# Marking half of the row one-hots on GpSimd in the inversion of the routing

**Profiler page.** How to read it: one execution, slowest core, us unless ns; L and a number is a source line. 1 busy time by engine, 2 the same in 40 slices (tenths; PEclk the granted TensorE clock), 3 DMA queues, 4 the chain that set the end, 5 groups by cost and what they waited for, 6 DMA issues and landing times.

```text
span 2210.0 us, 37642 instructions
## 1 busy us (share of the span) xinstructions
PE 2051.5 (93%) x11012; PEld 1688.2 (76%) x11012; DVE 1646.6 (75%) x3538; ACT 971.2 (44%) x1655; POOL 1318.1 (60%) x1554
## 2 busy tenths in 40 slices
PE   7999999999999894699999999988399999999996
PEld 5888888888888653588888888877378888888896
DVE  3888888888888659677777777766577777777785
ACT  2111111111111060376676667666266566566674
POOL 1999999999999630436666667554313333333342
PEclk8999999999999995699999999999799999999998
DMA  3111111111111144111111111112701111111110
GB/s 105 46 50 50 50 50 50 50 50 51 51 51 51 61 192 135 36 27 42 42 42 42 43 42 41 36 33 29 211 20 43 45 47 44 45 48 42 35 42 18
DMA packets 96260, 120.85 MB, mean 55 GB/s; under 512 B 14942, under 2 KB 83682, under 8 KB 95362
## 3 DMA queue, kind: packets, MB, share of 16 engines
q1 hardware_dynamic: 75330, 81.72, 12.6%
q0 software_dynamic: 18624, 36.51, 6.1%
q10 hardware_dynamic: 2176, 1.07, 0.2%
HBM read 82.42 MB, written 38.71 MB: 55 GB/s over the span
## 4 chain that ended last, share of the span: by engine, by line
PE 50%; DVE 2%; ACT 2%; issue 2%; SPq 1%; DMA 0%; POOL 0%; ACTq 0%; DVEq 0%; POOLq 0%
PE bank L1204 8%; PE bank L1206 8%; PE bank L1205 8%; PE bank L1539 7%; PE bank L1541 7%; PE bank L1540 7%; PE bank L1242 2%; PE bank L1199 1%; SPq L1156 1%; PE bank L1534 1%; PE bank L1576 1%; DVE w2s L1679 1%; ACT ht L1615 1%; ACT w2s L1604 1%; DVE w2s L1363 0%
## 5 line engine op out<-in xcount | busy, mean ns | idle before, releaser
L1522 POOL DMA_INDIRECT out<-orow,xg_b x194 | 194.9, 1005 | 423.5 <-DVE orow L1688 371.9
L1357 DVE SCALAR_TENSOR_TENSOR ht<-bank,ht 128x512 fp32r<-128x512 f32 x388 | 266.9, 689 | 171.5 <-ACT ht L1294 166.1
L1667 DVE SCALAR_TENSOR_TENSOR ht<-bank,ht 128x512 fp32r<-128x512 f32 x388 | 259.1, 685 | 150.1 <-ACT ht L1615 143.9
L1615 ACT ACTIVATE ht<-bank 128x512 fp32r<-128x512 f32 x388 | 229.0, 599 | 216.0 <-PE bank L1541 216.0
L1177 POOL DMA_INDIRECT regions<-srow,place_a x194 | 193.0, 995 | 205.4 <-DVE place_a L1448 160.3
L1294 ACT ACTIVATE ht<-bank 128x512 fp32r<-128x512 f32 x388 | 230.9, 596 | 185.1 <-PE bank L1206 181.7
L1167 POOL DMA_INDIRECT xg_a<-token_rows,pick x194 | 220.6, 1137 | 148.9 <-issue 148.6
L344 ACT ACTIVATE uparts<-us 128x540 fp32r<-128x540 f32 x64 | 41.9, 654 | 589.1 <-PE bank L373 482.5
L436 DVE TENSOR_TENSOR tmp<-bank,consts 90x512 f32<-90x512 f32 (+1 forms) x320 | 197.6, 618 | 50.0 <-POOL yb L520 37.0
L519 POOL TENSOR_TENSOR side<-tmp 90x256 f32<-90x256 f32 (+1 forms) x320 | 212.6, 665 | 17.6 <-DVE tmp L438 13.0
L520 POOL TENSOR_TENSOR side<-tmp 90x256 f32<-90x256 f32 (+1 forms) x320 | 212.5, 664 | 0.0
(11 more groups left out here) (235 smaller groups left out, 5394.8 us busy)
## 6 DMA issues: line engine op xcount, KB each, us to landing
us<-xc SPq DMA_DIRECT2D x64, 180.0 KB, 2.5
vs<-vc SPq DMA_DIRECT2D x64, 180.0 KB, 2.3
xe<-xc SPq DMA_DIRECT2D x64, 180.0 KB, 2.3
xg_b<-regions SPq DMA_DIRECT2D x41, 260.0 KB, 2.8
token_rows<-big SPq DMA_DIRECT2D x3, 2580.0 KB, 8.2
w_parts<-w1a SPq DMA_DIRECT2D x8, 512.0 KB, 6.9
w_whole<-w2a SPq DMA_DIRECT2D x8, 512.0 KB, 7.9
w_next<-w1b SPq DMA_DIRECT2D x8, 512.0 KB, 10.2
```

Of the source, the lines that this page charges most:

```text
L1357: V.scalar_tensor_tensor(ht[:, 1, cols], bank[:, g % 4, :], 0.0, ht[:, 0, cols].bitcast(F32), ALU.max, ALU.subtract).then_inc(hid_lo, 1)
L1615: nc.scalar.activation(ht[:, 0, 512 * g:512 * g + 512], bank[:, g % 4, :], ACT.Relu).then_inc(hid_hi, 1)
L1667: V.scalar_tensor_tensor(ht[:, 1, cols], bank[:, g % 4, :], 0.0, ht[:, 0, cols].bitcast(F32), ALU.max, ALU.subtract).then_inc(hid_lo, 1)
```

**Starting point.**

- median of three runs: 2211.37 us (2210.76 to 2214.62)
- the profiled execution's own time: 2211.84 us
- its span in the trace: 2210.0 us
- busy in the span: PE / DVE / ACT / POOL: 2051.5 / 1646.6 / 971.2 / 1318.1 us
- the loop: VectorE's first and last start: 850.64 and 895.25 us
- busy from 851 to 900 us: PE / DVE / ACT / POOL: 32.12 / 48.16 / 0.00 / 0.00 us

**Task.**

```python
def _moe_ref(x, w_gate, w1, w2):
    logits = x @ w_gate                       # 22912 x 8
    expert_idx = np.argmax(logits, axis=1)
    ...                                       # gate_w: softmax weight of the chosen expert
    for e in range(E):
        mask = expert_idx == e
        xe = x[mask]
        h = np.maximum(xe @ w1[e], 0.0)
        ye = h @ w2[e]
        out[mask] = gate_w[mask, None] * ye
```

**Patch.** GpSimd multiplies the last three pairs of columns of each step by the mark, in one operation, as soon as VectorE's row one-hots of the step are there; VectorE multiplies the first three. TensorE waits for GpSimd's part before the seventh matmul of a step. VectorE waits for GpSimd's operation of two steps earlier before it writes a buffer again.

```diff
+    row_hot, marked = sem("c_row_hot"), sem("c_marked")
...
+    HALF = GROUPS // 2                       # GROUPS is 6, SIDE 2, COLS 12
+
+    def of_columns(a, cols, k):
+        n = (cols.stop - cols.start) // SIDE
+        return a[:, cols].rearrange("p (g u) -> p g u", u=SIDE).unsqueeze(2).broadcast_to([P, n, k, SIDE])
...
         def _(pool):
...
+            pool.wait_ge(tables_in, 16)
+            for m in range(STEPS):
+                cols = slice(m * COLS + HALF * SIDE, (m + 1) * COLS)
+                wait(pool, used, m - 1)
+                pool.wait_ge(row_hot, m + 1)
+                nc.gpsimd.tensor_tensor(row_mark[m % 2][:, HALF:GROUPS, :, :], row_one[m % 2][:, HALF:GROUPS, :, :],
+                                        of_columns(mark, cols, P), ALU.mult).then_inc(marked, 1)
...
                 pe.wait_ge(hot, m + 1)
                 for u in range(COLS):
+                    if u == HALF * SIDE:
+                        pe.wait_ge(marked, m + 1)
                     mm = pe.matmul(bank[:, 2, 0:Q], row_mark[m % 2][:, u // SIDE, :, u % SIDE],
...
                 wait(dve, used, m - 1)
                 wait(dve, hot, m - 1)
+                wait(dve, marked, m - 1)
                 V.tensor_tensor(row_one[m % 2][:, :, :, :], numbers(P), of_columns(row_b, cols, P),
-                                ALU.is_equal).then_inc(chain, 1)
-                done[0] += 1
+                                ALU.is_equal).then_inc(row_hot, 1)
                 V.tensor_tensor(tile_one[m % 2][:, :, :, :], numbers(Q), of_columns(tile_b, cols, Q), ALU.is_equal)
-                dve.wait_ge(chain, done[0])
-                V.tensor_tensor(row_mark[m % 2][:, :, :, :], row_one[m % 2][:, :, :, :], of_columns(mark, cols, P),
+                dve.wait_ge(row_hot, m + 1)
+                V.tensor_tensor(row_mark[m % 2][:, 0:HALF, :, :], row_one[m % 2][:, 0:HALF, :, :],
+                                of_columns(mark, slice(m * COLS, m * COLS + HALF * SIDE), P),
                                 ALU.mult).then_inc(hot, 1)
```

More of the change, by code:

```diff
@@ L953, in numbers @@
                 return number[:, 0:k, :].unsqueeze(1).broadcast_to([P, GROUPS, k, SIDE])
-            def of_columns(a, cols, k):
-                return a[:, cols].rearrange("p (g u) -> p g u", u=SIDE).unsqueeze(2).broadcast_to([P, GROUPS, k, SIDE])
             dve.wait_ge(tables_in, 16)
```

**Outcome.** New time over old: 1.0056, so slower.

The changed kernel takes 2225.06 us (median of 4 runs, 2223.95 to 2227.82) against 2211.49 us before (4 runs): 1.0056 times, with a 95% interval of 1.0044 to 1.0068. It is slower by 13.6 us.

The account below looks back on a forecast made before the run. The prediction took VectorE to bound the loop, with GpSimd's time adding to it: 1.37 us x 15 = 20.6 us more, about 1 us back at the end, so 2211.4 + 19.6 = 2231 us, between 2218 and 2241 us.

Parts of the forecast that it names:

- VectorE bounds the loop, and the loop stands fully in the span: Loop of fifteen steps: VectorE runs three operations without gap, 3.03 us a step, 45 us in all; nothing gathered before its end.
- 0.43 us a step comes off VectorE: VectorE's marking in each loop step: the change takes half of its 0.87 us away, about 0.43 us.
- The two engines' times add instead of overlapping: Each loop step: VectorE's 2.60 us and GpSimd's 1.82 us add to about 4.4 us instead of 3.03.
- GpSimd's operation of 768 elements costs 1.82 us: GpSimd's share of each loop step: near 1.82 us, from 0.957 us for 360 elements and 2.36 us for 1024.
- About 1 us back at the end, since only six matmuls would follow the last mark: End of the loop: six matmuls instead of twelve follow the last mark, giving back about 1 us.
- The other side, a gain of 6.5 us by overlap: Loop: GpSimd's 1.82 us hides behind VectorE, saving 6.5 us, to about 2205 us; chance 0.07 of over 0.2% faster.

**Why the prediction was right, and which term was off.**

The main cause of the 13.6 us is that GpSimd's reads of SBUF and VectorE's operations with two operands in SBUF exclude one another. In each of the loop's 15 steps VectorE is relieved of 0.40 us and held up for 1.27 us: its half of the marks, 0.56 us without GpSimd, takes 1.82 us, and the step 3.90 us instead of 3.03. Fifteen times 0.87 us is 13.1 us.

- **VectorE bounds the loop, and the loop stands fully in the span: right.** Over both kernels VectorE has no gap in the loop, TensorE waits for it in every step, and the finished bank is copied out of PSUM 12.15 us later in a span that is 12.2 us longer.
- **0.43 us a step comes off VectorE: right but for 0.03 us.** With both halves left on VectorE in two operations a half takes 0.47 us from start to start, so 0.40 of the 0.87 us comes off; the kernel took 2213.19 us so, which can't be told from the time before.
- **The two engines' times add instead of overlapping: right, and shown.** The same GpSimd operation on scratch tensors that nobody else uses, beside VectorE's unchanged work, raised the step by 1.27 us to 4.30 us and the kernel to 2231.93 us, so shared data is not needed. With VectorE's marks moved to PSUM the operation ran through GpSimd's in 0.94 us, the next one with two SBUF operands was stretched instead, from 0.95 to 1.35 us, and the kernel took 2218.76 us. With GpSimd only filling SBUF, nothing was stretched and the step stayed 3.03 us. The Trainium skill, page "SBUF — State Buffer", section "Who interferes with whom", states just this for such operations: a VectorE instruction with two SBUF inputs contends with a GpSimd instruction that reads SBUF, and not with one that only writes it. These runs agree: VectorE's whole `row_mark` takes 2.21 us instead of 0.95 beside GpSimd's reads, and 0.95 beside its writes in the first step, the only one where a fill overlapped it; `tile_one` keeps its 1.37 us around a fill.
- **GpSimd's operation of 768 elements costs 1.82 us: too long, and the term that was mis-sized.** It was worked out from two f32 rows of other stages, 0.957 us for 360 elements and 2.36 us for 1024. With VectorE held at rest it took 1.47 us, and in the changed kernel 1.27 us of that stands in VectorE's way. Less the 0.40 us that VectorE is spared, this makes 0.87 us a step where the forecast had 1.37 (its terms, unrounded, give 1.39), and 13.1 us instead of 20.6. The number type is not the reason: the multiplication on scratch tensors made a step of 4.30 us in f32 as in bf16. Nor was the larger row stretched by a wait: one such operation took its 2.36 us from 790.00 us on, while VectorE did nothing. What else makes the two rows' operations longer (both work in place, one writes another type, and neither reads a repeated mark) was not tried. The Trainium skill, page "GPSIMD Engine Reference", section "Elementwise — side-by-side cycle accounting", has 4497 ns for a two-input addition of 2048 f32 elements; an estimate by proportion from that page is 1.69 us for 768, and the measured 1.47 us decides.
- **About 1 us back at the end, since only six matmuls would follow the last mark: wrong.** GpSimd's last mark ended at 907.93 us, before VectorE's, which it had held up; TensorE began at 908.40 us and did all twelve matmuls in 2.14 us, as before.
- **The other side, a gain of 6.5 us by overlap: did not come.** It needed bf16 operations that don't shut GpSimd out. In the changed kernel GpSimd's 1.47 us became 2.47, because it waited 1.0 us for `tile_one`, and VectorE's half mark then waited for GpSimd.

The forecast of 2231 us was 6 us too high: 7.5 us too much for the loop, nearly all of it GpSimd's operation, less the 1 us at the end that was not given back. The half microsecond that is left lies within the spread of the runs (2223.95 to 2227.82 us). The time lies in the forecast's range because the mechanism was right; a loss of 19.6 us stood against a measured 13.6.

**What to carry to other kernels.**

Before handing elementwise work to GpSimd, look at what VectorE does beside it: where GpSimd reads SBUF and VectorE's operations have two operands there, add the two engines' times instead of taking the longer one. Operations with one operand are not safe by that alone, as a cast in the next section shows. Here 768 elements cost VectorE 0.40 us, and on GpSimd they kept it from working for 1.27 us, three times as much; by these rates no share of the marks would pay while VectorE bounds the loop, though no other share was run. That the same split would cost nothing where VectorE has time to spare is argued, not shown. And an exclusion between engines does not show as idle time: look for an operation whose time grows while its shape stays or shrinks.

**What the runs showed of the hardware that was not expected.**

A fill of 768 elements by GpSimd took 0.74 us in the middle of VectorE's `tile_one` (1.37 us, unchanged), so it is GpSimd's reading that excludes these operations. An operand in PSUM takes a VectorE operation out of it, at a price: 0.94 us instead of 0.56 for the half mark. The marks in PSUM were f32 and those in SBUF bf16, and which of the two costs the time is not shown. GpSimd's multiplication takes the same 2.45 us beside VectorE for f32 and for bf16, of 768 elements each, about 1 us of it waiting. And the two engines took turns in every step: GpSimd came in behind `tile_one` though `row_mark` was ready to follow it without a gap, so VectorE's unbroken sequence did not shut GpSimd out until the next semaphore.

The trace of the kernel before shows more of this. Earlier in the routing GpSimd runs subtractions of 1024 f32 elements, 2.36 to 2.52 us each, one from 784.57 us, one from 800.91 us and the one in the third row; beside them VectorE has these rows:

```profile
784.64 0.49 DVE L857 TENSOR_TENSOR sh_c<-bank,mx_c 128x320 f32<-128x320 f32 x1
...
801.25 0.49 DVE L861 TENSOR_REDUCE mx_c<-eq_c 128x40 f32<-128x320 f32 x1
...
811.71 2.36 POOL L733 TENSOR_TENSOR w_parts<-w_parts 128x1024 fp32r<-128x1024 f32 x1 [3.13 <-ACT w_parts L804]
811.75 2.35 DVE L901 CAST tr_c<-tr_i_c 128x40 f32<-128x40 int32 x1
```

The first started 0.07 us into the subtraction that began at 784.57 us, with one operand in PSUM, and took 0.49 us; `eq_c`, of the same size and type but with both operands in SBUF, followed it and took 2.00. So the collision does not need the bf16 rate of the loop. But two operands are not needed for it either: the cast in the last row reads one operand in SBUF, takes 0.18 us elsewhere, and here took 2.35 us, to 0.03 us behind GpSimd's end, while a reduction with one operand (801.25 us) ran through GpSimd's operation in its usual 0.49. The cast is held in this way in the traces of all eight kernels; which operations with one operand are held is not shown.
